# A gated linear attention with two feed-forward layers on one core: the program of unit 0 written out operation by operation

## The edit

The stages of unit 0, its chunks, the preparation and the chunks of unit 1 and the first 16 steps are no longer placed by loops and tables: one list for each engine names every operation up to the end of unit 0 in its order (`name.pass`, `name.chunk` or `name.step`; `W` is a weight piece, `warm.16` is 16 unread products). The preparation of chunks 0, 1 and 2 is interleaved, unit 1's three chunks stand between the hidden and project products of unit 0, `trig` is split into `cos` and `sin`, `split_g` into `hi` and `lo`, `softplus` into three parts, and `exp_down` now writes its input tile. Waits count positions in the new orders. The tables for later units start elsewhere.

```diff
-PREP_START = {1: (-9.0, 1.0), 2: (6.0, 0.85), 3: (19.5, 0.9), 4: (33.5, 0.95)}
-CHUNK_START = {1: (7.0, 2.1), 2: (21.0, 2.8), 3: (36.0, 3.1), 4: (51.0, 3.4)}
+PREP_START = {2: (4.0, 0.45), 3: (19.0, 0.7), 4: (32.0, 0.75), 5: (47.0, 0.95)}
+CHUNK_START = {2: (20.0, 2.4), 3: (32.5, 3.5), 4: (48.5, 3.5), 5: (65.5, 3.6)}
...
+FIRST_DVE = """
+sq.0 r.0 t.0 mc.0 s.0 r.1 t.1 lscan.0 s.1 sgn.0 clamp.0 h1.0 lcarry.0 least.0 bad.0 h2.0 sq.1 pscan.0 sq.2 mc.1 sgn.1 wrap1.0 qd.0
+wrap2.0 r.2 pcarry.0 t.2 kd.0 h1.1 s.2 mc.2 lscan.1 h2.1 kc.0 sgn.2 qc.0 ks.0 pscan.1 clamp.1 qs.0 h1.2 wrap1.1 lcarry.1 least.1
+bad.1 wrap2.1 h2.2 qd.1 pcarry.1 kd.1 lscan.2 pscan.2 clamp.2 kc.1 lcarry.2 least.2 bad.2 qc.1 W wrap1.2 S0.0 S1.0 flag.0 qs.1
+ks.1 wrap2.2 qd.2 pcarry.2 kd.2 W kc.2 Y0.0 G0.0 ks.2 qc.2 W qs.2 W S0.1 S1.1 flag.1 W r.3 sq.3 t.3 mc.3 Y0.1 s.3 G0.1 W S0.2
...
+FIRST_ACT = """
+abs_re.0 sq_re.0 ln_re.0 sq_im.0 inv_re.0 abs_re.1 ln_w.0 ln_re.1 inv_re.1 inv_mag.0 ln_eps.0 TRIG atan.0 sq_re.2 sq_re.1 sq_im.2
+atan.1 sq_im.1 abs_re.2 EXP ln_w.1 ln_re.2 exp_up.0 ln_w.2 inv_re.2 exp_down.0 inv_mag.1 ln_eps.1 abs_turn.0 TRIG cos.0 atan.2 W
...
+FIRST_PE = """
+warm.16 S0.0 S1.0 T0.0 T1.0 Y0.0 G0.0 warm.8 S0.1 S1.1 T0.1 T1.1 Y0.1 G0.1 warm.8 S0.2 S1.2 T0.2 T1.2 Y0.2 H.0 H.1 H.2 H.3 H.4 P.0
+H.5 G0.2 P.1 P.2 H.6 P.3 H.7 P.4 H.8 H.9 P.5 H.10 P.6 S0.3 P.7 S1.3 H.11 T0.3 T1.3 Y0.3 G0.3 H.12 P.8 S0.4 H.13 S1.4 P.9 T0.4 P.10
+T1.4 Y0.4 H.14 P.11 G0.4 S0.5 S1.5 P.12 Y0.5 H.15 H.16 P.13 P.14 P.15 H.17 H.18
+""".split()
+
+FIRST_SP = """
+W qk.0 W const v.0 v.1 v.2 W W a.1 W qc.0 qs.0 qc.1 W qs.1 general.0 v.3 qc.2 W qs.2 general.1 qk.1 W v.4 W a.2 general.2 W W W W
+W v.5 qc.3 W qs.3 qk.2 W general.3 v.6 general.4 v.7 general.5 v.8
+""".split()
+
+FIRST_POOL = """
+check.0 ks.0 kc.0 check.1 kc.1 check.2 general.0 ks.1 kc.2 ks.2 general.1 general.2 check.3 kc.3 ks.3 general.3 general.4
+general.5
+""".split()
...
                 elif what == "exp_down":
+                    acted("exp_up")
                     done("bad")
-                    last = A(z, y, ACT.Exp, scale=-1.0)
+                    last = A(y, y, ACT.Exp, scale=-1.0)
                 elif what == "abs_turn":
-                    acted("exp_down")
+                    done("kd")
+                    done("pcarry")
                     last = A(y, x, ACT.Abs)
...
                 pe.wait_ge(w_hi, 1)
-                pe.wait_ge(prep[0], dve_n("ks"))
+                pe.wait_ge(prep[0], dve_n("qc", 0))
...
-            warm_up(48)
             pe.wait_ge(const_loaded, 48)
-            for kind, c, i in BANKED[:n_banked("Y", CH, 0) - 5]:
-                attention(kind, c, i)
-            for g in range(AHEAD):
-                hidden(g, lambda at: None)
-            for step in range(STEPS1 + STEPS2):
+            for name in FIRST_PE:
+                what, at = name.split(".")
+                if what == "warm":
+                    warm_up(int(at))
+                elif what == "H":
+                    hidden(int(at), lambda at: None)
+                elif what == "P":
+                    project(int(at), lambda at: None)
+                else:
+                    attention(what[0], int(at), int(what[1]))
+            for step in range(FT, STEPS1 + STEPS2):
```

More of the change, by code:

```diff
@@ L111, in slots_per_step, with prep_times @@
     return table
-def prep_times(offsets, after=-1.0):
+def prep_times(offsets):
     times = []
@@ L125, in chunk_times @@
     times = []
-    for u in range(1, NU):
+    for u in range(2, NU):
         start, each = CHUNK_START.get(u, (FT * (u - 1) + 2.0, 3.67))
@@ new lines @@
+add.7 W lo.6 W hi.7 r.4 lo.7 sq.4 add.8 S0.3 flag.3 W S1.3 hi.8 t.4 add.9 W mc.4 lo.8 W s.4 Y0.3 add.10 hi.9 add.11 lo.9 hi.10
+lo.10 G0.3 S0.4 lscan.4 sgn.4 S1.4 hi.11 h1.4 lo.11 h2.4 add.12 Y0.4 hi.12 pscan.4 G0.4 lo.12 clamp.4 S0.5 S1.5 wrap1.4 lcarry.4
+least.4 bad.4 wrap2.4 add.13 Y0.5 add.14 hi.13 pcarry.4 hi.14 lo.13 kd.4 lo.14 add.15 add.16 hi.15 lo.15 hi.16 lo.16 kc.4 ks.4
+add.17
+""".split()
+FIRST_ACT = """
+abs_re.0 sq_re.0 ln_re.0 sq_im.0 inv_re.0 abs_re.1 ln_w.0 ln_re.1 inv_re.1 inv_mag.0 ln_eps.0 TRIG atan.0 sq_re.2 sq_re.1 sq_im.2
@@ new lines @@
+sp1.4 sp2.4 sp3.4 TRIG cos.3 sp1.5 sin.3 EXP sp2.5 sp3.5 abs_re.4 sp1.6 sp2.6 sp3.6 sp1.7 ln_re.4 W sp2.7 W sp3.7 W inv_re.4
+sq_re.4 sp1.8 sq_im.4 sp2.8 sp3.8 W sp1.9 sp2.9 ln_w.4 sp3.9 W T0.3 sp1.10 T1.3 sp2.10 W sp3.10 sp1.11 sp2.11 Y0.3 sp3.11
+inv_mag.4 sp1.12 ln_eps.4 sp2.12 TRIG atan.4 EXP sp3.12 sp1.13 T0.4 Y0.4 sp2.13 sp3.13 sp1.14 T1.4 sp2.14 sp3.14 exp_up.4
+exp_down.4 Y0.5 sp1.15 sp2.15 sp3.15 sp1.16 sp2.16 sp3.16 abs_turn.4 TRIG cos.4 sin.4 sp1.17 EXP sp2.17 sp3.17
+""".split()
+FIRST_PE = """
@@ new lines, with after_first @@
+W v.5 qc.3 W qs.3 qk.2 W general.3 v.6 general.4 v.7 general.5 v.8
+""".split()
+FIRST_POOL = """
+check.0 ks.0 kc.0 check.1 kc.1 check.2 general.0 ks.1 kc.2 ks.2 general.1 general.2 check.3 kc.3 ks.3 general.3 general.4
+general.5
+""".split()
+def after_first(times, first):
+    return [(max(at, float(FT)), what) for at, what in times if len(what) == 3 or f"{what[0]}.{what[1] + CH - 1}" not in first]
+DVE_AT = slots_per_step(after_first(DVE_PREP, FIRST_DVE) + DVE_CHUNK, 3)
+ACT_AT = slots_per_step(after_first(ACT_PREP, FIRST_ACT) + ACT_CHUNK, 2)
@@ new lines, in order_by_pass @@
+def order_by_pass(first, table, ops):
+    names = [name.split(".") for name in first if name.split(".")[0] in ops]
+    order = {n: [what for what, at in names if int(at) == n] for n in range(len(PASSES))}
+    for key in sorted(table):
+        for what, *at in table[key]:
+            if len(at) == 1 and what in ops:
+                order[at[0] + CH - 1].append(what)
+    assert all(sorted(done) == sorted(ops) for done in order.values())
+    return order
+DVE_ORDER = order_by_pass(FIRST_DVE, DVE_AT, DVE_OPS)
@@ L155, in queue_times @@
         times += [(start + scale * PREP_DVE[part] + 0.5, ("turn", u, part)) for part in PARTS]
-        if u > 1:
-            times.append((start + scale * PREP_DVE["bad"] + 0.3, ("check", u)))
+        times.append((start + scale * PREP_DVE["bad"] + 0.3, ("check", u)))
+        if u == 1:
+            times += [(start + scale * PREP_DVE["r"] - 1.0, ("load_a", 1)), (start + scale * PREP_DVE["r"], ("load_qk", 1))]
         if u + 1 < NU:
@@ L168, in queue_times @@
     times.append((X2_AT - 5.0, ("load_x2", 0)))
-    return [what for at, what in sorted(times, key=lambda x: x[0]) if at >= 0]
+    done = [f"{what}.{n}" for what, n in ((name.split(".") + [0])[:2] for name in FIRST_SP + FIRST_POOL)]
+    names = {"turn": lambda u, part: f"{part}.{u + CH - 1}", "load_a": lambda u: f"a.{u}", "load_qk": lambda u: f"qk.{u}",
+             "check": lambda u: f"check.{u + CH - 1}"}
+    return [what for _, what in sorted(times, key=lambda x: x[0]) if what[0] not in names or names[what[0]](*what[1:]) not in done]
 def v_column(h, part):
@@ L276, in roles, with dve_n, act_n @@
         return (t_a, t_b, t_c, t_d) if u % 2 == 0 else (t_a, t_b, t_d, t_c)
[L278 to L282, removed]
+    def dve_n(what, n):
+        return DVE_ORDER[n].index(what) + 1
+    def act_n(what, n):
+        return ACT_ORDER[n].index(what) + 1
     def width(u):
@@ L330, in load_a @@
             def load_a(u):
[L331 to L335, removed]
+                for n in passes_of(u - 1):
+                    dma.wait_ge(act_prep[n], max(act_n("sq_re", n), act_n("sq_im", n)))
+                    dma.wait_ge(prep[n], dve_n("sgn", n))
                 dma.dma_start(row(re), aT_re[:, u:u + 1, :]).then_inc(a_loaded, 16)
@@ L443, in load_w2 @@
                 dma.dma_start(stage2[:, i % W2_SLOTS, :], weights[2 + i // HALF][:, f * HD:(f + 2) * HD]).then_inc(w2_loaded[i % W2_SLOTS], 16)
[L445 to L454, removed]
+            pieces = 0
+            for name in FIRST_SP:
+                what, *at = name.split(".")
+                if what == "W":
+                    load_w(pieces)
+                    pieces += 1
+                elif what == "const":
+                    for dst, src in zip((c_upto, c_ident, c_sides), consts):
+                        dma.dma_start(dst[...], src).then_inc(const_loaded, 16)
+                elif what == "v":
+                    load_v(int(at[0]))
+                elif what == "qk":
+                    load_qk(int(at[0]))
+                elif what == "a":
+                    load_a(int(at[0]))
+                elif what == "general":
+                    general(int(at[0]))
+                else:
+                    assert what in PARTS[:2]
+                    turn_q(int(at[0]), what)
             for what, *args in queue_times():
@@ L567, in _ @@
             chain = 0
[L568 to L575, removed]
+            for name in FIRST_POOL:
+                what, n = name.split(".")
+                if what == "check":
+                    check(int(n))
+                elif what == "general":
+                    chain = general(int(n), chain)
+                else:
```

(127 more changed lines are left out.)

50 lines of the change are left out of this document (22 added, 28 removed).

## What the kernel has to compute

```python
mag = sqrt(a_re**2 + a_im**2); scale = minimum(mag, 0.999) / (mag + 1e-6)
for t in range(S):                       # B=4, H=8, S=768, D=48
    new_re = ar * S_re - ai * S_im       # ar, ai: scaled a_re, a_im of step t
    new_im = ar * S_im + ai * S_re
    S_re, S_im = new_re + k_t (x) v_t, new_im
    y[:, :, t] = einsum('bhd,bhde->bhe', q[:, :, t], S_re)
x = y as (3072 tokens, 384)
x = (relu(h) + log1p(exp(-abs(h)))) @ w_out,   h = x @ w_in      # 384 -> 2048 -> 384
out = (elu(h)) @ w2_out,                       h = x @ w2_in     # 384 -> 2048 -> 384
```

## Baseline

| what | value |
|---|---|
| median of 3 runs | 1074.73 us (1074.56 to 1075.66) |
| profiled execution, its own time | 1075.25 us |
| its span | 1073.1 us |
| TensorE busy | 962.4 us (90%) |
| VectorE busy | 641.8 us (60%) |
| ScalarE busy | 558.2 us (52%) |
| GpSimd busy | 36.8 us (3%) |
| mean granted TensorE clock | 0.969 |

### Its profile

The page is one execution under the profiler, slowest core; times in us unless marked ns, Lnnn a source line. Parts: engine busy times, 40 slices in busy tenths (PEclk is TensorE's granted clock), DMA queues, the critical chain, the costliest instruction groups (busy, mean ns, idle before and its releaser), DMA issues.

```text
span 1073.1 us, 16251 instructions
## 1 busy us (share of the span) xinstructions
PE 962.4 (90%) x6352; PEld 873.3 (81%) x6352; DVE 641.8 (60%) x1084; ACT 558.2 (52%) x893; POOL 36.8 (3%) x76
## 2 busy tenths in 40 slices
PE   0068669969999999999999999999999999999998
PEld 0067658869889999999999999888888888888886
DVE  6825767768687787877874467534545344444433
ACT  8425654675776856768664377433333333333332
POOL 0120010000100101001010000000000000000000
PEclk9976889989999999999999999999999999999999
DMA  7471082171550915509053044100101010010000
GB/s 252 146 134 39 39 133 63 32 150 48 71 147 22 167 41 77 149 11 164 10 73 59 1 140 148 52 1 20 40 1 59 1 58 2 1 59 1 30 0 30
DMA packets 35681, 71.67 MB, mean 67 GB/s; under 512 B 4208, under 2 KB 20720, under 8 KB 35568
## 3 DMA queue, kind: packets, MB, share of 16 engines
q1 hardware_dynamic: 32304, 60.90, 22.0%
q0 software_dynamic: 3264, 9.44, 6.6%
HBM read 42.01 MB, written 9.44 MB: 48 GB/s over the span
## 4 chain that ended last, share of the span: by engine, by line
PE 73%; DVE 9%; DMA 8%; ACT 5%; issue 3%; POOL 1%; SPq 0%; ACTq 0%; DVEq 0%; POOLq 0%
PE acc L1074 10%; PE hps L1054 10%; PE acc L1076 10%; PE acc L1075 10%; PE hps L1056 10%; PE hps L1055 10%; DMA kT<-kq 7%; PE aps L1005 5%; PE aps L1034 4%; PE aps L1027 2%; PE aps L1009 1%; POOL kT L563 1%; ACT L590 1%; DVE t_b L809 1%; DMA stage<-w_in_dram 1%
## 5 line engine op out<-in xcount | busy, mean ns | idle before, releaser
L691 ACT ACTIVATE sp<-hps 128x512 f32<-128x512 f32 x96 | 57.5, 599 | 224.1 <-PE hps L1056 224.1
L898 DVE SCALAR_TENSOR_TENSOR sp<-hps,sp 128x384 f32<-128x384 f32 (+1 forms) x224 | 136.2, 608 | 49.7 <-ACT sp L684 40.6
L909 DVE TENSOR_SCALAR gh<-sp 128x512 fp32r<-128x512 f32 x96 | 41.0, 427 | 202.9 <-PE acc L1076 202.9
L1074 PE MATMUL acc<-gh,wb_h 128*128 128x384 f32 x384 | 134.8, 351 | 3.0 <-DVE gl L912 2.3
L1076 PE MATMUL acc<-gh,wb_l 128*128 128x384 f32 x384 | 129.2, 337 | 0.0
L1075 PE MATMUL acc<-gl,wb_h 128*128 128x384 f32 x384 | 129.1, 336 | 0.0
L1074 PE MATMUL acc<-gh,wa_h 128*128 128x512 f32 x288 | 112.0, 389 | 0.0
L1075 PE MATMUL acc<-gl,wa_h 128*128 128x512 f32 x288 | 112.0, 389 | 0.0
L1076 PE MATMUL acc<-gh,wa_l 128*128 128x512 f32 x288 | 112.0, 389 | 0.0
L680 ACT ACTIVATE sp<-hps 128x384 f32<-128x384 f32 x128 | 62.5, 488 | 58.8 <-PE hps L1056 58.4
L907 DVE CAST gh<-sp 128x384 fp32r<-128x384 f32 x128 | 45.5, 356 | 79.1 <-PE acc L1076 78.4
(11 more groups left out here) (133 smaller groups left out, 2043.0 us busy)
## 6 DMA issues: line engine op xcount, KB each, us to landing
stage<-w_in_dram SPq DMA_DIRECT2D x16, 384.0 KB, 3.8
stage<-w_out_dram SPq DMA_DIRECT2D x16, 384.0 KB, 3.4
vs<-v_in_dram SPq DMA_DIRECT2D x24, 224.0 KB, 2.6
qq<-qT_in_dram SPq DMA_DIRECT2D x8, 576.0 KB, 4.0
kq<-kT_in_dram SPq DMA_DIRECT2D x8, 576.0 KB, 5.1
y<-y_sb SPq DMA_DIRECT2D x24, 192.0 KB, 6.7
x_in<-y SPq DMA_DIRECT2D x6, 768.0 KB, 5.2
out_dram<-y_sb SPq DMA_DIRECT2D x18, 256.0 KB, 2.3
```

The source lines that it names most:

```text
L898: V.scalar_tensor_tensor(whole, hps[g % 3][:, 0:width(u)], 0.0, whole, ALU.max, ALU.add).then_inc(g_sum, 1)
L1074: MM(ps, w_h[:, f, d, :], gh[:, g % 2, 0:n], start=f == 0, stop=False)
```

## On the chip

Run time went down by 4.2%.

The changed kernel takes 1030.7 us (median of 4 runs, 1025.39 to 1032.74), beside 1075.2 us of the kernel before on the same chip: a ratio of 0.9578 (95% interval 0.9541 to 0.9615), 44.5 us less. The prediction had 1048 us and a range down to 1032, so the gain was forecast too small.

The account below looks back on a forecast made before the run. VectorE's work up to 205 us was taken as the bound: 129.56 us at 85% from 6 us gives 158, plus 20 for waits 178 instead of 205, so 27 us less: 1074.7 becomes 1048 us, 8 in 10 between 1032 and 1066.

Parts of the forecast that it names:

- VectorE's preparation holds up TensorE at the start: Start of the kernel: TensorE has no work for 52.3 us, until VectorE has prepared all of unit 0.
- The first scores start some 25 us earlier: Unit 0's chunk 0: no longer waiting for chunks 1 and 2, its scores should start some 25 us earlier.
- the hidden products about 35 us earlier: End of unit 0: chunks 1 and 2 prepared under chunk 0's attention, hidden products start about 35 us earlier than 105 us.
- The unread products cost nothing: Unit 0's chunks: the 48 old unread products ran in a wait and cost nothing; the new 32 mostly do too.
- VectorE at 85% load: Up to the 46 products, about 15 of 16 steps: VectorE's 129.56 us of work, 85% busy from 6 us on.
- the second term, the 20 us: Same stretch: 20 us more for waits of a fixed order (tables, turns by DMA), putting the 46 products at 178 us.
- The first term, 158 us: Same stretch: 6 + 129.56 / 0.85 = 158 us until the 46 products at the probed line are done.
- The stretch behind is carried along unchanged: Behind 205 us, TensorE busy for 844.96 of 868 us: no product and little order changes, so its length stays.
- The way to the other side: One late operation holds all behind it, steps behind 205 us slow: 1085 us; slower by over 0.2% given 0.09.

## Afterwards

### Why the gain was larger than predicted

The kernel became 44.5 us faster (1075.2 to 1030.7 us), where 27 us had been predicted (1048, range 1032 to 1066). The main cause is the order of the work on engines that each run one program in order, in two places that add: the preparation of unit 0 (25.2 us) and the first 16 feed-forward steps (18.8 us).

The table has the kernels with a part put back as it was. In the rows with "stages" VectorE and ScalarE prepare unit 0 stage by stage for all three chunks. "Turns by part" are the DMAs into `qT` and `kT`, issued for one part of all chunks before the next part. "Weight pieces" are nine of VectorE's splits of weights, and ScalarE's with them, ahead of chunk 0's operands. The second column is the median time; the others, all in us, are from one profiled execution: when the first scores and the first hidden product start, and how long it is from there to the first copy of unit 0's finished accumulators, which comes behind step 15, and from there to the end.

| part put back | median time | first scores | first hidden product | from there to the copy behind step 15 | rest of the span |
|---|---|---|---|---|---|
| (kernel before) | 1075.2 | 66.7 | 104.7 | 102.9 | 865.5 |
| (kernel after) | 1030.7 | 37.9 | 74.4 | 88.3 | 866.6 |
| order of the steps | 1049.5 | 35.5 | 72.1 | 104.8 | 870.6 |
| stages of unit 0 | 1038.9 | 50.6 | 79.9 | 89.0 | 865.8 |
| stages and turns by part | 1044.6 | 58.2 | 90.2 | 87.7 | 866.0 |
| stages, turns and weight pieces | 1055.9 | 70.3 | 102.1 | 86.7 | 866.6 |
| unread products (left out) | 1029.3 | 36.3 | 71.4 | 89.4 | 866.9 |
| tables of later units | 1026.1 | 36.7 | 73.5 | 87.7 | 864.0 |

The start gives 25.2 us (1055.9 - 1030.7), which split into 8.2 us for interleaving the chunks' preparation, 5.7 us for turning by chunk, and 11.3 us for moving the weight pieces behind chunk 0's operands. Each of the three is uncertain by a few microseconds (by the ratios to before they are 10.8, 4.1 and 10.9 us), and the split is in the order in which the parts were put back; other orders were not tried. The order of the first 16 steps gives the rest: 18.8 us with the new start (1049.5 - 1030.7), and 19.3 us with the old one (1075.2 - 1055.9). The second figure also holds the 2.6 us by which the hidden products start earlier than before with that start put back: its unread products stand partly between the chunks, where the kernel before had idle time.

Point by point:

- **VectorE's preparation holds up TensorE at the start, until all of unit 0 is prepared.** Right in the main. The wait of 52.3 us became 25.3 us. But the old wait ended with chunk 0's last operand, at 52.2 us, and those of chunks 1 and 2 came at 54.3 and 56.4 us; what held chunk 0 up were the stages of all three ahead of it, and the weight pieces between them. The new wait ends one operand early; chunk 0's last one comes at 27.6 us, 24.6 us earlier than before.
- **The first scores start some 25 us earlier, the hidden products about 35 us earlier.** The first was 28.8 us and the second 30.3 us: sizes near enough, but partly by luck: the reason given, that chunk 0 no longer waits for chunks 1 and 2, did not bring most of it. With the three chunks prepared in stages again the first scores came 12.7 us later, the hidden products only 5.5 us later, and the kernel took 1038.9 us. The order of the DMAs that turn the operands and the place of the weight pieces ahead of chunk 0 were not in the argument as gains, and they are worth 17.0 us together (1055.9 - 1038.9).
- **The unread products cost nothing.** Right; leaving them out gave 1029.3 us. They also bring nothing: without them the granted clock in chunks 1 and 2 is 0.50, the lower of its two levels (1.2 of 2.4 GHz), and the hidden products start 3.0 us sooner. The 16 score products of a chunk take 3.75 us at the lower level (in the changed kernel's chunk 0, after TensorE was idle for 7.1 us) and 2.02 us at the upper (in chunk 0 with the stages put back, after 1.3 us). The Trainium skill, "TensorE: Matmul & The Clock Gate", Part 1, has the array idle at 1.2 GHz and busy at 2.4 GHz, and the trace agrees. In the changed kernel those microseconds lie beside waits for operands. With stages and turns by part put back they do not: there chunk 0 keeps TensorE busy for 12.3 of 12.5 us at 0.50. What unread products are worth in that order was not measured.
- **VectorE at 85% load sets when the first 15 steps are done: 158 us, and 20 us more for waits of a fixed order.** This is the step that failed, by the second term, the 20 us. The 46 products of the last of the three projection lines that the kernel before had done by 205 us were done at about 157.5 us, 47 us earlier and not 27. The 20 us were taken over from the waits of the kernel before, on the ground that a fixed order has such waits. But the kernel before had a fixed order too, and the change replaced it: TensorE's idle time between the first hidden product and the copy behind step 15 fell from 22.8 to 8.8 us. With the old order of the steps put back alone, it was 24.4 us (104.8 us less 80.4 busy), and the stretch was 104.8 us long although it began at 72.1 us, against 102.9 us when it began at 104.7.
- **The first term, 158 us.** Its size came out, at 157.5 us, but its mechanism is not shown, and two of its inputs were off in ways that cancel. VectorE did 122.9 us of work by then and not 129.6, at 81% load and not 85% (6 + 122.9 / 0.81 = 158); before the change it was 129.5 us at 65%. In the new stretch TensorE is nearer its limit, busy for 79.5 of 88.3 us, with VectorE busy for 71.6. With the old order of the steps VectorE had nearly the same work, 72.5 us, and the stretch was 16.5 us longer. In all three kernels TensorE has 80 us of work in the stretch, and the length goes with its idle time: 22.8 us before, 8.8 us after, 24.4 us with the old order.
- **The stretch behind is carried along unchanged.** Right: 865.5 us before, 866.6 us after.
- **The way to the other side: one late operation holds all behind it, and the steps behind 205 us slow down.** It did not happen. The longest wait left in the first 16 steps is one of 6.3 us ahead of unit 1's first scores, where the old order waited 8.3 us for unit 1's keys. The profile names no releaser for it, but the DMAs of unit 1's turned queries were issued from 100.9 us on, took up to 14.2 us to land, and TensorE went on at 116.5 us.

By 158 us for the 46 products the time would have been 1074.7 - 47 = 1028 us. The sum without the allowance was within 3 us of the measured time, in part by the luck of the first term.

### What to carry to other kernels

When a change rewrites the order in which engines take their work, the waits of the old order must not be carried over as an allowance for the new one: list TensorE's waits in the stretch, and ask of each whether the operation that ends it now stands earlier in its engine's order. Here two waits of more than 8 us each (8.6 and 8.3) came from preparation of a later unit standing ahead of the first softplus (the activation behind the first layer), and from late turns; the list of waits had shown both. The first went to 2.1 us with the new order, the second only to 6.3. What stands ahead of the first operation of the critical engine can cost its full length and more: nine weight splits of 0.95 us on VectorE, with ScalarE's part of the pieces and their loads, made chunk 0's operands 13.6 us later and the kernel 11.3 us slower, and leaving five of them out of the steps behind made those only 1.0 us shorter (86.7 us, against 87.7). A low clock is only worth raising where TensorE bounds the stretch.

### What the runs showed of the hardware

The DMAs that turn unit 0's operands (64 KB each) took from 2.2 to 8.6 us to land. With the stages and the turns by part put back, the last part on each queue (`qT<-qq`, `kT<-kq`) took a median of 7.3 and 7.2 us from issue to landing; with the stages alone, so with the turns by chunk, it was 5.7 and 3.6 us, and in the changed kernel, where they are spread further, 3.1 and 2.7 us. The order by part is not enough to explain this: the kernel before issued them by part too, and took 5.4 and 3.7 us, and with the weight pieces put back as well it was 5.9 and 4.8 us. What made the difference is open. The rows are from the stretch from 35 to 72 us, first of the kernel with stages and turns by part, then of the kernel before, then of the changed kernel:

```profile
qT<-qq SPq DMA_DIRECT2D x9, 64.0 KB, 7.3
kT<-kq POOLq DMA_DIRECT2D x9, 64.0 KB, 7.2
```

```profile
qT<-qq SPq DMA_DIRECT2D x9, 64.0 KB, 5.4
kT<-kq POOLq DMA_DIRECT2D x9, 64.0 KB, 3.7
```

```profile
qT<-qq SPq DMA_DIRECT2D x6, 64.0 KB, 3.1
kT<-kq POOLq DMA_DIRECT2D x6, 64.0 KB, 2.7
```

The Trainium skill, "DMA: Bandwidth & Descriptors", Anatomy of one DMA, gives about 2 us of fixed cost to one DMA issued by GpSimd, plus its bytes at 436 GB/s; for 64 KB that makes an estimate of 2.15 us. The quickest turn from GpSimd's queue, 2.2 us, is near it, so the trace agrees; the largest median there, 7.2 us, is more than three times the quickest.
